# The two paths behind TensorE's branch in the expert layer change places, and the first feature group after them is issued inside each

## The edit

In TensorE's program the condition is turned round. Before, the general path stood directly behind the branch and the short sequence behind the general path. Now the short sequence stands directly behind the branch, and the general path behind it. Before, both paths met ahead of the feed-forward layer. Now each path issues the first of the 36 groups of that layer at its own end, and they meet ahead of the second group. To allow this, `ff_block` takes the range of groups that it issues; `out_product` and `ff_block` are moved up in the text, and are otherwise as they were. Semaphores, tiles and the programs of the other engines are unchanged.

```diff
-        many = pe.value_load(many_t[0:1, 0:1], min_val=0, max_val=1)
+        few = pe.value_load(few_t[0:1, 0:1], min_val=0, max_val=1)
         lift_first(0)
         chunk(0, 0, 0)
-        with pe.If(many > 0):
+
+        def out_product(bk, par, t, dst):
...
+        def ff_block(bk, par, first=False, last=False, fs_of=range(KF2)):
+
+            pe.wait_ge(f_yl, KD * (bk + 1))
+            for f in fs_of:
...
+        with pe.If(few > 0):
+            for e in range(1, E):
+                chunk(e, e % 2, e, e < E - 1, WN[e], WN[(e + 1) % E], True)
+            ff_block(0, 0, first=True, fs_of=range(1))
+        with pe.Else():
             pe.wait_ge(r_tab, 2)
             chunks_left(pe, 0, 0, 0, chunk)
...
             chunks_left(pe, E - 1, i, 1, chunk)
-        with pe.Else():
-            for e in range(1, E):
-                chunk(e, e % 2, e, e < E - 1, WN[e], WN[(e + 1) % E], True)
-
-        def out_product(bk, par, t, dst):
...
-        def ff_block(bk, par, first=False, last=False):
-
-            pe.wait_ge(f_yl, KD * (bk + 1))
-            for f in range(KF2):
...
-        ff_block(0, 0, first=True)
+            ff_block(0, 0, first=True, fs_of=range(1))
+        ff_block(0, 0, first=True, fs_of=range(1, KF2))
```

More of the change, by code:

```diff
@@ L1773, in ff_block @@
                     out_product(bk - 1, 1 - par, o, bank[7])
-        ff_block(0, 0, first=True)
+        with pe.If(few > 0):
[3 more added lines that the diff above has]
+        with pe.Else():
+            pe.wait_ge(r_tab, 2)
+            chunks_left(pe, 0, 0, 0, chunk)
+            with pe.Fori(0, 3) as n:
+                for r in (1, 0):
+                    e = 2 * n + 2 - r
+                    i = first_chunk(pe, e)
+                    chunk(i, r, e)
+                    chunks_left(pe, e, i, r, chunk)
+            i = first_chunk(pe, E - 1)
+            chunk(i, 1, E - 1)
+            chunks_left(pe, E - 1, i, 1, chunk)
+            ff_block(0, 0, first=True, fs_of=range(1))
+        ff_block(0, 0, first=True, fs_of=range(1, KF2))
         pe.wait_ge(m_lo, 5)
```

## The computation

```python
for t in range(S):                       # attention, S = 768, D = 48, per batch and head
    state = alpha[:, :, t, :, None] * state + np.einsum('bhd,bhe->bhde', k[:, :, t], v[:, :, t])
    y[:, :, t] = np.einsum('bhd,bhde->bhe', q[:, :, t], state)
...
expert_idx = np.argmax(logits, axis=1)   # experts: E = 8, 384 -> 1024 -> 384
for e in range(E):
    mask = expert_idx == e
    if not mask.any():
        continue
    h = np.maximum(x[mask] @ w1[e], 0.0)
    out[mask] = gate_w[mask, None] * (h @ w2[e])
...
h = np.maximum(np.maximum(x @ w1, x @ w2), x @ w3)   # feed-forward: 384 -> 768
return h @ w_out                                     # 768 -> 384
```

## The kernel as it stood

| what | value |
|---|---|
| time, median of 3 executions | 718.96 us (716.21 to 719.14) |
| span of the profiled execution, first to last instruction | 714.3 us |
| its own time outside the span | not recorded; the three executions above are the times |
| TensorE busy | 681.6 us, 95% of the span |
| weight loads, beside the matmuls | 611.0 us, 86% |
| VectorE, ScalarE, GpSimd busy | 306.1, 270.3, 337.6 us |
| mean granted clock of TensorE | 0.985 of full speed |
| chain that ended last | TensorE 78%, issue 12%, VectorE 3%, GpSimd 2% |

### Profiler output for the unedited kernel

How to read it: one execution, slowest core, us unless ns; L and a number is a source line. 1 busy time by engine, 2 the same in 40 slices (tenths; PEclk the granted TensorE clock), 3 DMA queues, 4 the chain that set the end, 5 groups by cost and what they waited for, 6 DMA issues and landing times.

```text
span 714.3 us, 13437 instructions
## 1 busy us (share of the span) xinstructions
PE 681.6 (95%) x5277; PEld 611.0 (86%) x5278; DVE 306.1 (43%) x666; ACT 270.3 (38%) x586; POOL 337.6 (47%) x272
## 2 busy tenths in 40 slices
PE   5899999967989999999999999999999999999995
PEld 5788888855979999999999988888888888888885
DVE  7889998986611221212221344223223223233221
ACT  5788999872425344334342122111111111112110
POOL 5234444553656688687689356340530432410112
PEclk9999999987999999999999999999999999999998
DMA  9999896113462983452633042020020000000001
GB/s 193 206 194 201 213 206 171 69 71 117 174 213 79 260 320 116 158 201 72 226 76 102 37 151 73 12 96 12 24 96 0 22 22 11 22 11 1 22 23 44
DMA packets 130868, 77.08 MB, mean 108 GB/s; under 512 B 106000, under 2 KB 121128, under 8 KB 130800
## 3 DMA queue, kind: packets, MB, share of 16 engines
q1 hardware_dynamic: 121840, 61.08, 31.3%
q0 software_dynamic: 4032, 9.80, 3.7%
q10 hardware_dynamic: 4928, 5.29, 2.4%
HBM read 61.72 MB, written 14.44 MB: 107 GB/s over the span
## 4 chain that ended last, share of the span: by engine, by line
PE 78%; issue 12%; DVE 3%; POOL 2%; ACT 0%; POOLq 0%; DVEq 0%
PE bank L1662 46%; PE bank L1689 5%; PE bank L1690 5%; PE bank L1691 5%; PE bank L1429 4%; PE bank L1526 3%; PE bank L1467 3%; PE bank L1535 2%; PE bank L1477 2%; PE bank L1637 2%; PE bank L1514 1%; POOL out L661 1%; PE bank L1456 1%; PE bank L1420 1%; DVE hTl L1338 0%
## 5 line engine op out<-in xcount | busy, mean ns | idle before, releaser
L1662 PE MATMUL bank<-yh,ml 128*128 128x512 f32 x324 | 127.6, 394 | 0.0
L1662 PE MATMUL bank<-yh,mh 128*128 128x512 f32 x324 | 126.9, 392 | 0.0
L661 POOL DMA_INDIRECT out<-oo,ids x24 | 23.6, 985 | 197.3 <-DVE oo L1369 197.3
L602 POOL TENSOR_TENSOR wsp<-raw,wsp 128x1536 fp32r<-128x1536 f32 x28 | 97.6, 3510 | 27.1 <-ACT wsp L899 27.0
L1338 DVE SCALAR_TENSOR_TENSOR hTl<-bank,hTh 128x384 fp32r<-128x384 f32 (+4 forms) x64 | 37.1, 579 | 163.7 <-ACT hTh L881 163.4
L1662 PE MATMUL bank<-yl,mh 128*128 128x512 f32 x324 | 91.8, 392 | 0.0
L1662 PE MATMUL bank<-xh,wsp 128*128 128x384 f32 (+6 forms) x402 | 84.8, 347 | 3.7 <-issue 2.7
L951 ACT CAST gh<-t 128x512 fp32r<-128x512 f32 x36 | 22.3, 620 | 154.0 <-DVE t L1380 154.0
L1662 PEld LDWEIGHTS bank<-xh,wsp 128*128 128x128 f32 x402 | 71.3, 191 | 5.5 <-issue 4.3
L881 ACT ACTIVATE hTh<-bank 128x384 fp32r<-128x384 f32 (+4 forms) x64 | 32.6, 510 | 106.2 <-PE bank L1662 106.2
L1662 PEld LDWEIGHTS bank<-yl,mh 128*128 128x128 f32 x324 | 60.9, 188 | 13.6
(11 more groups left out here) (258 smaller groups left out, 1232.0 us busy)
## 6 DMA issues: line engine op xcount, KB each, us to landing
raw<-in_moe_w SPq DMA_DIRECT2D x14, 1536.0 KB, 6.7
nat<-in_k SPq DMA_DIRECT2D x32, 144.0 KB, 3.1
nat<-in_q SPq DMA_DIRECT2D x32, 144.0 KB, 4.1
vt<-in_v SPq DMA_DIRECT2D x32, 144.0 KB, 3.1
attention_rows<-xc SPq DMA_DIRECT2D x4, 1152.0 KB, 6.6
yT_ff<-expert_columns SPq DMA_DIRECT2D x6, 768.0 KB, 4.9
nat<-in_alpha SPq DMA_DIRECT2D x30, 144.0 KB, 3.8
stg<-in_moe_w SPq DMA_DIRECT2D x3, 1152.0 KB, 17.6
```

The costliest lines, as they stand in the source:

```text
L602: g.tensor_tensor(wsp[:, to, 1, n, part], raw[:, n, part], wsp[:, to, 0, n, part].bitcast(f32), ALU.subtract).then_inc(w_lo[n], 1)
L661: g.indirect_dma_start(out=out, out_offset=bass.IndirectOffsetOnAxis(ap=ids[:, i, 0:1], axis=0), in_=oo[i % 2][:], in_offset=None).then_in ...
L1662: last = mm(o, x, y, start=(n == 0), stop=(n == len(todo) - 1))
```

## A guess before measuring

TensorE was taken to bound the kernel from the experts to the end; 4.42 us removed less 2.3 us at the moved jump saves 2.1, so 718.96 - 2.1 = 716.9 us, range 713.9 to 719.6.

## On the chip

The kernel now needs 0.62% less time.

| | before | after |
|---|---|---|
| median of 6 executions | 718.11 us (716.21 to 719.14) | 712.76 us (711.06 to 718.33) |
| ratio | | 0.9938, 95% interval 0.991 to 0.9966 |
| span of the profiled execution | 714.3 us | 709.3 us |
| from the first expert matmul to the end of that span | 714.3 - 172.88 = 541.4 us | 709.3 - 172.19 = 537.1 us |

The kernel became 0.62% faster. The profiled execution of the changed kernel took 711.06 us.

A forecast was written before the change was run, and what follows sets the result against it.

The forecast's parts named there:

- The hole is the fetch of a far target: At the branch after expert 0, TensorE's 2.71 us stand was read as fetching the target of the jump over the general path.
- The jump is only moved, not removed: The short sequence must now jump over the general path after the feed-forward's first group, near 412 us.
- What the moved jump costs: After the feed-forward's first group: about 1.5 us of gap (nothing to 2.7) and about 0.8 us of slow clock, together 2.3.
- The sum without this term: Behind expert 0: 2.71 us of hole plus 1.71 us of slow clock in the next 27 matmuls, 4.42 us removed.
- An earlier gap of the same kind: A TensorE gap of 4.09 us before the branch, taken as the most the new jump could cost.
- The DMA load: At the jump's new place, near 412 us, the DMA engines were taken to be 43% busy, against 97% at the hole.
- The strongest way to the other side: New jump costs the full 4.09 us and the slow clock twice 1.71: 722.0 us, slower; chance of slower 0.08.
- the old price: Behind expert 0, the 2.71 us hole and 1.71 us of slow clock, which the change was to remove: 4.42 us.

## Afterwards

### Why the prediction was too cautious

The change made the kernel 0.62% faster, because TensorE no longer waits at full DMA load for the instructions behind a far jump. That hole stood behind expert 0 and took 2.71 us, and in the profiled execution another 1.71 us went to a slow clock behind it: 4.42 us of about 718. The measured ratio, 0.9938 (0.991 to 0.9966), is 2.4 to 6.5 us; from the first expert matmul to the end the profiled executions differ by 4.3 us.

**The hole is the fetch of a far target: right.** With the general path emptied and the branch left as it was, the hole went and the ratio was 0.9931 (0.9914 to 0.9948). The Trainium skill, "Runtime: NRT & Kernel Launch", section "Instruction fetch mechanics", says that a taken branch to code outside the engine's loaded window must wait for a DMA fetch. The trace agrees: with the far target TensorE stood 2.71 us and a 16 KB instruction packet came inside that stretch; with the near one it did not stand. At the moved jump TensorE doesn't stand either, since the fetch starts while 3.2 us of its matmuls are still in hand.

**The jump is only moved, not removed: right, as far as the packets show.** In the changed kernel a 16 KB instruction packet that the sequence of the program doesn't explain starts at 403.89 us, behind the experts; I read it as the moved jump's target.

**What the moved jump costs: wrong, and this is the step that failed.** The prediction subtracted about 1.5 us of hole and 0.8 us of slow clock at the new place, and so forecast 2.1 us saved. Both are 0: the matmuls run through at full clock. The sum without this term, 4.42 us, fits what came. The term itself, 2.3 us, makes up more than half of the 4.1 us between forecast and median. Another 0.85 is the base: the prediction subtracted from 718.96 us, the median of three executions, and that of six is 718.11. The remaining 1 us lies within the interval of the ratio. Two readings led to the term.

- "An earlier gap of the same kind", 4.09 us before a matmul of the routing step, stood for what such a jump can cost. It is of another kind. The chain named it "issue", but the changed kernel's waits put the same 4.1 us down to VectorE's one-hot table, and in the kernel before too VectorE wrote this table from 162.49 us on, until just before the matmul that reads it started at 163.35. A gap called "issue" has no cause named yet; it has to be held against the other engines' work at its end.
- The DMA load was taken as a mean over 8 us, 43%, around the place where the group's matmuls end. The fetch starts earlier. In the changed kernel TensorE's sequencer is ahead of its matmuls, and the target's packet starts 3.2 us before the end of the group, where the DMA engines are 8% busy (402.9 to 403.9 us). From there to the end of the group they are 58% busy, and the fetch is hidden all the same.

**Which part of the change does it.** DMA load is the main cause of the old hole; at the new place the fetch starts early enough to be hidden. With one weight load held back in the kernel before, the order of the paths unchanged, the hole was gone in the one run made, and the part from the first expert matmul to the end took 537.4 us, against 541.4 before and 537.1 in the changed kernel. Without that load the instruction packet of the target started 2.7 us before expert 0's matmuls ended; with it, 0.2 us after. How the load delays it (in the queue, in the memory or ahead of the request) stays open. The old jump was a compare and branch; with an unconditional jump in its place a hole of 2.60 us was left, so the compare is not what holds it.

Exchanging the paths alone, with no feed-forward group in them, left 0.28 us of hole and gave a ratio of 0.9944 (0.9922 to 0.9966); the measured times do not separate it from the full change. The group's share is that last 0.28 us and a reserve: with two unused copies of 1536 KB made to run up to the jump, the kernel without the group had a hole of 5.05 us there, with a slow clock behind it, and the kernel with the group none, though in it the copies had ended when its jump's target was fetched. The reserve is no more than the matmuls in hand. With three unused loads that made TensorE wait within the group, only its last 2.36 us of matmuls stood ahead of the jump while the DMA engines were 98% busy, and the kernel with the group had a hole of 5.01 us behind it. That the group is only a reserve here was not what I first held: I had expected 2.0 to 2.7 us of hole without it.

**The strongest way to the other side**, a full 4.09 us and twice the slow clock at the new place, did not come in the changed kernel. But it is real under load: with the copies and without the group, the hole of 5.05 us and the slow clock behind it made the part from the first expert matmul to the end 7.5 us longer than without copies; and with the unused loads the changed order itself had 5.01 us of hole, and 0.50 of the clock behind it.

What stays open is how much of the old price is the slow clock on average. The profiled kernel before lost 1.71 us in the 27 matmuls behind the hole, the first of expert 1; the run with the unconditional jump had a hole of 2.60 us at the same place, kept the full clock, and lost 0.24 us in them. And with the weight load held back the same matmuls took 5.11 us with no hole and at full clock, so not all beyond 4.70 us need be the clock. The interval of the ratio (2.4 to 6.5 us of 718) holds either price.

### What to carry to other kernels

Where a short usual path and a long rare one stand behind a branch on the engine that sets the end, let the usual path follow the branch directly, and place the jump that skips the rare one where the DMA engines are idle and some microseconds of work with no open wait stand ahead of it. Read the DMA share where the sequencer reaches the jump, some 3 us ahead of the matmuls here, not as a mean around the place. Before a gap called "issue" is used as a price, look for an operation of another engine that ends where it ends.

### What the runs showed of the hardware

- Whether the wait for a far target is hidden depends on what else the DMA engines do. Where they were quiet, the target's instruction packet started 2.7 to 3.2 us ahead of the end of the issued matmuls; under full load it started 0.2 us behind it in the kernel before, and 2.3 us behind it with the unused loads. Where there was a hole, the next matmul came 2.5 to 3.0 us after that packet's start, under load or not (205.79 to 208.27 in the kernel before, 447.62 to 450.30 with the unused loads, 405.63 to 408.35 with the copies, 401.26 to 404.21 with the paths exchanged alone).
- The loop of the feed-forward layer jumps back over two blocks, some 100 us of matmuls, without a hole. In the kernel before, its first pass brings four packets (from 451 to 531 us), and its second pass none: the next packet starts at 653.9 us. So a jump back to code that has been run may be free.
- A hole of 2.71 us was followed by a granted clock of 0.50, the 1.2 GHz level, and one of 2.60 us at the same place by no fall of the clock (1.00, the 2.4 GHz level).
